# Weight products of a two-layer MLP behind windowed attention, regrouped into 2x2 blocks with seven block products

### What is the reference?

```python
# attention: batch 4, heads 8, seq 768, head_dim 64; chunks of 32 queries, 16 keys to the left, 8 to the right
scores = scale * np.matmul(q_c, k_full.transpose(0, 1, 3, 2))
scores = scores - np.max(scores, axis=-1, keepdims=True)
a = np.exp(scores)
a = a / (np.sum(a, axis=-1, keepdims=True) + 1e-09)
out[:, :, c_start:c_end] = np.matmul(a, v_full)
# first MLP
h = x @ w_in
g = h * np.clip(h + 3.0, 0.0, 6.0) / 6.0
x = g @ w_out
# second MLP
h = x @ w_in
g = np.maximum(0.01 * h, h)
return g @ w_out
```

### What does the change do?

Each of the four weight products is computed in 2x2 blocks by the Winograd form of Strassen's method, with seven block products in place of eight. The blocks are halves of the tokens of a batch (2 x 384), halves of the inner dimension and pairs of output tiles. GpSimd builds four sums of weight blocks, and VectorE four sums of activation blocks (`make_t`, `make_td`). Products that share a partial sum add up in the same PSUM bank: ScalarE copies the bank out (`snap`) between two products and VectorE adds another bank (`sum_block`, `d_add`). Weights are held as seven blocks in high and low parts, which fill SBUF so far that the hidden features no longer stay there. Each layer is two phases, "up" (first product, 4 batches of 8 chunks) and "down" (second product); the gated activations are written to DRAM (`g_dram`) by up and read back by down. Splitting of activations is now on operands of 768 elements per partition: 7 per batch in up, 28 per batch in down. Attention of the first batch, 12 groups, runs alone ahead of the first product; each later batch's attention is spread over the up phase of the batch before it. The mask is now two extra rows of q and k, so the scores' mask addition is gone. GpSimd no longer splits weights; ScalarE and VectorE do. Host layouts of inputs and output follow.

```diff
+SEQ = (1, 2, 6, 5, 7, 3, 4)
+O_SLOT = {op: i for i, op in enumerate(SEQ)}
+OFFSET = {op: 2 * i for i, op in enumerate(SEQ)}
+W_SLOT = {2: 0, 1: 1, 4: 2, 5: 3, 6: 4, 7: 5, 3: 6}
+A_, B_, C_, D_ = range(4)
+ROLE = {1: A_, 2: C_, 3: D_, 4: C_, 5: B_, 6: A_, 7: D_}
+T_OF = {7: 0, 5: 1, 6: 2, 4: 3}
+NB = 4
+CH = 8
+NJ = NB * CH
+UP = 7 * NJ
+UNITS_PER = 4
+U_SLOTS = 7 * (NJ - 1) + OFFSET[4] + 4
+SNAP1, SUM11, SNAP2, SNAP5, SUM22, SUM12 = 1, 3, 5, 7, 9, 11
+BEND = {11: 4, 22: 10, 12: 12, 21: 13}
+GATE = {11: 5, 22: 11, 12: 13, 21: 14}
+LEFT_BLOCKS = (22, 11, 12, 21)
...
+def down_order():
+    order = [(0, 2)]
+    for b in range(NB):
+        order += [(b, 1), (b, 3), (b, 6), (b, 7), (b, 5)] + ([(b + 1, 2)] if b + 1 < NB else []) + [(b, 4)]
     return order
...
+UNITS = [(b, op, u) for b, op in down_order() for u in range(UNITS_PER)]
+D_AT = {unit: n for n, unit in enumerate(UNITS)}
+ND = len(UNITS)
+RING = 7
+assert ND % RING == 0 and UP == len(U_AT) and len(G_AT) == 4 * NJ
...
+        w_hi = sb("w_hi", [P, CH, 7, 256], 0, F32R)
+        w_lo = sb("w_lo", [P, CH, 7, 256], W_BYTES, F32R)
+        o_hi = sb("o_hi", [P, 7, 2, TH], 2 * W_BYTES, F32R)
+        o_lo = sb("o_lo", [P, 7, 2, TH], 2 * W_BYTES + O_BYTES, F32R)
...
+        x = sb("x", [P, 2, KT, TH], R0)
+        t3 = sb("t3", [P, 2, TH], R0 + 12288)
+        t2 = sb("t2", [P, 2, TH], R0 + 15360)
+        probs_first = sb("probs_first", [P, PAIRS, KEYS], R0 + 12288)
...
+        G = sb("G", [P, 4, CH, TH], R0)
+        d4 = sb("d4", [P, 2, TH], R0 + 49152)
+        d1 = sb("d1", [P, 2, TH], R0 + 52224)
+        d2 = sb("d2", [P, 2, TH], R0 + 55296)
...
+        G_ROLE = {11: C_, 12: D_, 21: A_, 22: B_}
+        U_H = {11: lambda J: s1[:], 22: lambda J: s5[:], 12: lambda J: s2[J % 2][:], 21: lambda J: ps[:, J % 3, 0:TH]}
+        BANK_A, BANK_B, BANK_C, BANK_D = slice(0, 2), slice(2, 4), slice(4, 6), slice(6, 8)
+        def u_bank(J, op):
+            return {2: 3, 5: 4, 3: 4}.get(op, J % 3)
+        def d_bank(b, op):
+            if op == 4 and b == NB - 1:
+                return BANK_C
+            return {3: BANK_A, 1: BANK_B, 6: BANK_B, 5: BANK_B, 2: BANK_C, 7: BANK_D, 4: BANK_D}[op]
...
+            def store_g(m, J, blk):
+                n = g_index(m, J, blk)
+                sp.wait_ge(gated, n + 1)
+                sp.dma_start(g_dram[m, J // CH, G_ROLE[blk], J % CH], g[:, n % 4, :]).then_inc(g_stored[n % 4], 16)
+            def load_g(m, b, role, u):
+                sp.dma_start(g_block(b, role, u), g_dram[m, b, role, 2 * u:2 * u + 2].rearrange(
+                    "c p t -> p c t")).then_inc(g_loaded[(role + b) % 4][u], 16)
...
+                nc.gpsimd.tensor_tensor(w_sum[:, 0, :], raw[:, 3, :], raw[:, 2, :], ALU.add).then_inc(w_summed, 1)
+                nc.gpsimd.tensor_tensor(w_sum[:, 2, :], raw[:, 1, :], raw[:, 3, :], ALU.subtract).then_inc(w_summed, 1)
+                pool.wait_ge(w_summed, 4 * n + 1)
+                nc.gpsimd.tensor_tensor(w_sum[:, 1, :], w_sum[:, 0, :], raw[:, 1, :],
+                                        ALU.subtract).then_inc(w_summed, 1)
+                pool.wait_ge(w_summed, 4 * n + 3)
+                nc.gpsimd.tensor_tensor(w_sum[:, 3, :], raw[:, 0, :], w_sum[:, 1, :],
+                                        ALU.subtract).then_inc(w_summed, 1)
...
+            def u_product(m, J, op):
+                b, c = divmod(J, CH)
+                if b == 0:
+                    weights = {1: w01_ready, 2: w01_ready, 4: w2_ready}.get(op, wS_ready)
+                    pe.wait_ge(weights, CH * 2 * m + c + 1)
+                if c == 0:
+                    pe.wait_ge(o_ready, o_count_u(m, b, op))
+                if op == 1:
+                    if J >= 3:
+                        pe.wait_ge(gated, g_index(m, J - 3, 21) + 1)
+                    elif m == 1:
+                        pe.wait_ge(*((d_summed[12], NB) if J < 2 else (d_snapped[5], NB)))
+                elif op == 2:
+                    if J:
+                        pe.wait_ge(summed[11], NJ * m + J)
+                    elif m == 1:
+                        pe.wait_ge(d_snapped[5], NB)
+                elif op == 5:
+                    if J:
+                        pe.wait_ge(summed[12], NJ * m + J)
+                    elif m == 1:
+                        pe.wait_ge(d_summed[21], NB)
+                elif op == 6:
+                    pe.wait_ge(snapped1, NJ * m + J + 1)
+                elif op == 7:
+                    pe.wait_ge(snapped2, NJ * m + J + 1)
+                elif op == 3:
+                    pe.wait_ge(snapped5, NJ * m + J + 1)
                 else:
...
+                    pe.wait_ge(summed[22], NJ * m + J + 1)
                 n = 0
...
+                for e in range(2):
+                    wh, wl = (w[:, c, W_SLOT[op], e * P:(e + 1) * P] for w in (w_hi, w_lo))
+                    oh, ol = (o[:, O_SLOT[op], e, :] for o in (o_hi, o_lo))
+                    for wt, ot in ((wh, oh), (wh, ol), (wl, oh)):
+                        last = nc.tensor.matmul(ps[:, u_bank(J, op), 0:TH], wt, ot,
+                                                start=(n == 0 and op in (1, 2, 5)), stop=(n == 5), skip_group_check=True)
                         n += 1
...
+            def d_unit(m, n):
+                b, op, u = UNITS[n]
+                if u == 0:
+                    d_waits(m, b, op)
+                pe.wait_ge(o_ready, o_count_d(m, n))
+                fresh = op in (1, 2, 3, 7) or (op == 4 and b == NB - 1)
+                banks = d_bank(b, op)
+                for cc in range(2):
+                    c = 2 * u + cc
+                    if b == 0:
+                        weights = {1: w01_ready, 2: w01_ready, 4: w2_ready}.get(op, wS_ready)
+                        pe.wait_ge(weights, CH * (2 * m + 1) + c + 1)
+                    oh, ol = (o[:, n % RING, cc, :] for o in (o_hi, o_lo))
+                    for e in range(2):
+                        wh, wl = (w[:, c, W_SLOT[op], e * P:(e + 1) * P] for w in (w_hi, w_lo))
+                        for i, (wt, ot) in enumerate(((wh, oh), (wh, ol), (wl, oh))):
+                            last = nc.tensor.matmul(ps[:, banks.start + e, 0:TH], wt, ot,
+                                                    start=(fresh and c == 0 and i == 0),
+                                                    stop=(c == CH - 1 and i == 2), skip_group_check=True)
+                last.then_inc(d_done, 1)
...
+            for n in range(3):
+                scores(n)
+            for n in range(GPS):
+                turn(n)
+                if n + 3 < GPS:
+                    scores(n + 3)
+                mix(n)
+            for m in range(2):
+                up(m)
+                for n in range(ND):
+                    d_unit(m, n)
...
+            def snap1(m, J):
+                act.wait_ge(u_done, u_count(m, J, 1))
+                if J:
+                    act.wait_ge(gated, g_index(m, J - 1, 11) + 1)
+                nc.scalar.copy(s1[:], ps[:, J % 3, 0:TH]).then_inc(snapped1, 1)
+            def snap2(m, J):
+                act.wait_ge(u_done, u_count(m, J, 6))
+                if J >= 2:
+                    act.wait_ge(gated, g_index(m, J - 2, 12) + 1)
+                elif m == 1 and J == 1:
+                    act.wait_ge(y_stored[22], 16 * NB)
+                nc.scalar.copy(s2[J % 2][:], ps[:, J % 3, 0:TH]).then_inc(snapped2, 1)
...
+            def centre(n):
+                s = ps[:, score_bank(n), 0:PAIRS * KEYS].rearrange("p (a b) -> p a b", a=PAIRS)
+                dve.wait_ge(scored, n + 1)
+                if n >= 2:
+                    dve.wait_ge(centred, n - 1)
+                nc.vector.reduce_max(row_max[:, n % 2], s, AX_X).then_inc(max_ready, 1)
+                dve.wait_ge(max_ready, n + 1)
+                nc.vector.tensor_tensor(probs_of(n), s, row_max[:, n % 2].unsqueeze(2).to_broadcast(per_key),
                                         ALU.subtract).then_inc(centred, 1)
...
+            def low_u(m, b, op):
+                dve.wait_ge(o_hi_ready, o_count_u(m, b, op))
+                nc.vector.tensor_tensor(o_lo[:, O_SLOT[op]], u_source(op), o_hi[:, O_SLOT[op]].bitcast(F32),
+                                        ALU.subtract).then_inc(o_ready, 1)
+            def low_d(m, n):
+                b, op, u = UNITS[n]
+                dve.wait_ge(o_hi_ready, o_count_d(m, n))
+                nc.vector.tensor_tensor(o_lo[:, n % RING], g_block(b, ROLE[op], u), o_hi[:, n % RING].bitcast(F32),
+                                        ALU.subtract).then_inc(o_ready, 1)
...
+            def make_td(m, b, kind, u):
+                a, bb, c, d = (g_block(b, role, u) for role in (A_, B_, C_, D_))
+                if kind == 0:
+                    dve.wait_ge(g_loaded[(B_ + b) % 4][u], 16 * (NB * m + b + 1))
+                    nc.vector.tensor_tensor(d, d, bb, ALU.subtract).then_inc(t_made, 1)
+                elif kind == 1:
```

(282 more changed lines are left out.)

918 lines of the change are left out of this document (443 added, 475 removed).

### What does the profiler show before the change?

One profiled execution on the slowest core, in us unless ns is written; L12 is line 12 of the kernel. 1 busy time (PEld: TensorE's weight loads), 2 busy tenths in 40 slices (PEclk: granted clock), 3 DMA queues, 4 the chain that ended last, 5 costly groups with the idle time before them and its releaser, 6 DMA issues.

```text
span 1202.1 us, 19976 instructions
## 1 busy us (share of the span) xinstructions
PE 1181.0 (98%) x7872; PEld 1106.1 (92%) x7872; DVE 495.0 (41%) x1002; ACT 383.0 (32%) x780; POOL 113.3 (9%) x110
## 2 busy tenths in 40 slices
PE   5999999999999999999999999999999999999998
PEld 3999999999999999999999999999998999999997
DVE  6756464545535545455343323323232323333222
ACT  2553333333323333333332223222222323222222
POOL 5550000000000000000079400000000000000000
PEclk9999999999999999999999999999999999999999
DMA  7452222112112121121054201010100101010000
GB/s 227 141 149 84 62 68 83 45 51 86 46 39 90 53 71 45 51 86 30 21 147 151 69 1 53 1 53 0 52 0 0 52 0 52 0 53 1 27 1 27
DMA packets 53128, 68.16 MB, mean 57 GB/s; under 512 B 3904, under 2 KB 35136, under 8 KB 53056
## 3 DMA queue, kind: packets, MB, share of 16 engines
q1 hardware_dynamic: 53056, 67.12, 18.2%
HBM read 54.53 MB, written 12.58 MB: 56 GB/s over the span
## 4 chain that ended last, share of the span: by engine, by line
PE 93%; DVE 4%; ACT 1%; DMA 1%; issue 1%; POOL 0%; SPq 0%; ACTq 0%; DVEq 0%
PE ps_h L390 44%; PE ps_y L414 22%; PE ps_y L408 21%; PE ps_a L350 3%; PE ps_b L375 2%; PE ps_b L368 2%; DVE probs L597 1%; DVE g_lo L620 1%; DVE probs L584 0%; DMA w_raw<-in_moe_w_in 0%; DVE row_sum L593 0%; DVE row_max L582 0%; ACT w_hi L462 0%; DVE row_sum L591 0%; DVE probs L579 0%
## 5 line engine op out<-in xcount | busy, mean ns | idle before, releaser
L390 PE MATMUL ps_h<-x_hi,w_hi 128*128 128x384 f32 (+1 forms) x1088 | 361.8, 333 | 2.8 <-issue 1.9
L390 PE MATMUL ps_h<-x_hi,w_lo 128*128 128x384 f32 (+1 forms) x1088 | 356.0, 327 | 0.0
L390 PE MATMUL ps_h<-x_lo,w_hi 128*128 128x384 f32 (+1 forms) x1088 | 355.2, 326 | 0.0
L390 PEld LDWEIGHTS ps_h<-x_hi,w_hi 128*128 128x128 f32 x1088 | 205.5, 189 | 11.5 <-issue 1.3
L390 PEld LDWEIGHTS ps_h<-x_lo,w_hi 128*128 128x128 f32 x1088 | 205.6, 189 | 5.9 <-issue 1.1
L390 PEld LDWEIGHTS ps_h<-x_hi,w_lo 128*128 128x128 f32 x1088 | 205.4, 189 | 0.0
L620 DVE TENSOR_TENSOR g_lo<-act_f,g_hi 128x384 fp32r<-128x384 f32 (+1 forms) x272 | 153.9, 566 | 114.2 <-ACT g_hi L492 111.0
L615 DVE TENSOR_TENSOR act_f<-act_f,ps_h 128x384 f32<-128x384 f32 x128 | 70.9, 554 | 284.3 <-ACT act_f L486 284.3
L408 PE MATMUL ps_y<-g_hi,w_hi 128*128 128x384 f32 (+1 forms) x576 | 187.0, 325 | 0.9 <-POOL w_lo L339 0.6
L408 PE MATMUL ps_y<-g_hi,w_lo 128*128 128x384 f32 (+1 forms) x576 | 183.0, 318 | 0.0
L408 PE MATMUL ps_y<-g_lo,w_hi 128*128 128x384 f32 (+1 forms) x576 | 182.7, 317 | 0.0
(11 more groups left out here) (46 smaller groups left out, 773.8 us busy)
## 6 DMA issues: line engine op xcount, KB each, us to landing
q_T<-in_q_t SPq DMA_DIRECT2D x48, 256.0 KB, 3.0
k_T<-in_k_t SPq DMA_DIRECT2D x48, 192.0 KB, 3.6
v_win<-in_v_w SPq DMA_DIRECT2D x48, 192.0 KB, 2.7
w_raw<-in_moe_w_in SPq DMA_DIRECT2D x32, 256.0 KB, 2.9
w_raw<-in_moe_w_out SPq DMA_DIRECT2D x32, 256.0 KB, 2.7
q_T<-x SPq DMA_DIRECT2D x8, 768.0 KB, 5.7
out<-y_out SPq DMA_DIRECT2D x7, 768.0 KB, 4.0
x<-y_out SPq DMA_DIRECT2D x12, 384.0 KB, 3.4
```

Source lines behind the costliest of these rows:

```text
L390: last = nc.tensor.matmul(ps_h[:, t % H_BANKS, 0:cols.stop - cols.start], w, x[:, par, kt, cols], start=(n == 0), stop=(n == 3 * KT - 1))
```

### How fast was the old version?

| | |
|---|---|
| median of 3 runs | 1203.33 us |
| the profiled execution's own time | 1203.93 us |
| its span in the profile | 1202.1 us |
| TensorE matmul busy | 1181.0 us, 98%, 7872 instructions |
| TensorE weight load busy | 1106.1 us, 92% |
| VectorE busy | 495.0 us, 41% |
| ScalarE busy | 383.0 us, 32% |
| GpSimd busy | 113.3 us, 9% |
| DRAM read and written | 54.53 MB and 12.58 MB |
| granted TensorE clock | 1.00 over the span |

### Did it help?

The kernel now needs 5.6% less time.

The changed kernel took 1136.73 us, the median of 4 runs (1134.83 to 1140.18), against 1203.8 us before: a ratio of 0.9444, 95% interval 0.9428 to 0.9461, so 5.6% faster, 67 us. The profiled execution took 1137.01 us, with a span of 1135.2 us.

What follows compares the result with a forecast made beforehand. The prediction took TensorE to bound the kernel and summed start 55, products 915, attention inside the layer 63, stalls in layer one's up phase 55 and stalls elsewhere 7 to 1095 us, range 1055 to 1150.

Steps and rivals of the forecast that it cites:

- the stall terms: TensorE's waits: 50 to 60 us in layer one's up phase, about 10 elsewhere; 55 and 7 us in the sum.
- The products set the end; 5376 of them instead of 6144 cost 915 us.: Weight products on TensorE: at 170 ns per 384-column matmul, 915 us, 131 us less, all on the path.
- Attention of 12 groups alone delays the first product to 55 us.: Kernel start: 12 groups at 3.7 us of TensorE work each, plus the fill, take about 55 us, against 29.5 before.
- The other 36 groups cost 1.75 us each.: Attention inside the layer: 36 groups cost TensorE about 1.75 us each, 63 us.
- VectorE's load stalls TensorE 50 to 60 us in up 1 (55 in the sum).: Layer one's up phase: VectorE's 93 us in batch 0, 75 in batches 1 and 2, stall TensorE 50 to 60 us.
- Other phases and the passages between them lose about 10 us (7 in the sum): Outside layer one's up phase: TensorE stalls about 10 us more in the other phases and between them.
- the spill, the activations written to DRAM by an up phase and read back by the down phase, is hidden: Down phase: VectorE has 47 us of work per 57, the spill moves about 110 GB/s, expected to be hidden.
- The way to the other side: Rival for every phase: VectorE sets the pace, 30% over TensorE's 915 us, about 1310 us; slower was given 0.05.

### Why was the prediction right, and where its sum was off?

The main cause: TensorE sets the kernel's pace before and after, and the change takes one of eight block products from it. With an eighth block product put back into the new schedule the kernel took 1253.9 us instead of 1136.7, so its absence is worth 117 us. The new schedule by itself costs 50 us, the distance of those 1253.9 us from the 1203.8 before. The difference is the measured 67 us. Of what the schedule costs, two pieces are shown by runs: spreading a burst of loads gave back 24.2 us and leaving out the splits that make the weights' low parts on VectorE 14.7. A later start of the products is the third (58.9 us instead of 29.5), less some 16 us for eight groups of attention that no longer run between them (at the 2.04 us each took there); this last piece is read from the traces alone. The pieces don't add up to the 50 exactly: the two runs had seven products, where TensorE's waits cost about 16 us more than with eight (133 us of product time bought 117). The other parts of the change, the mask as extra rows of q and k and the new layouts, were not run alone.

The forecast was 1095 us, within 1055 to 1150; the time, 1136.7, lies inside, 42 above it. That the stall terms came out near their sum is partly luck: the forecast had 20 us too much in up 1 and 29 too little elsewhere. Step by step, against the span of 1135.2 (up 1 and up 2 are the up phases of the first and second layer):

- *The products set the end; 5376 of them instead of 6144 cost 915 us.* The mechanism held: the down phases ran without idle time, at 233.75 and 234.75 us. The size was off by 17 us. The 170 ns for each came from whole percents of the chain of waits; the distance of matmul starts in the trace was 173.3 ns, and 5376 of them are 932 us. It would have been read directly from the timeline before, where the 384-column products of one block start 173 to 174 ns apart.
- *Attention of 12 groups alone delays the first product to 55 us.* It was 58.9.
- *The other 36 groups cost 1.75 us each.* They cost 2.04, 73 us instead of 63: the shares of three lines in the chain, again only whole percents.
- *VectorE's load stalls TensorE 50 to 60 us in up 1 (55 in the sum).* Mis-sized and partly misplaced. VectorE was indeed nearly full in the first batch (89.0 of 98.1 us) but had room in the second (67.1 of 85.0 us, where the forecast had 75 of 79). All of up 1 lost 35 us beyond products and attention, and a good third of that was a burst of loads: with it spread, up 1 was 13.7 us shorter. With VectorE's 74 us of weight splits left out, the whole kernel gained 14.7 us.
- *Other phases and the passages between them lose about 10 us (7 in the sum), and the spill, the activations written to DRAM by an up phase and read back by the down phase, is hidden.* This is the step that failed. Up 2, the down phases beyond their products and the tail lost 36 us. In the down phases the spill was hidden as forecast, at 116 to 127 GB/s. But its first loads were issued as a burst of 12 just before each down phase; the weight load behind them took 9.6 and 10.0 us to land, ScalarE waited for it with a snapshot (its copy of a PSUM bank) behind it in its program, and TensorE stood 9.2 us in up 1 and 9.3 in up 2. With these loads spread over the up phase the kernel took 1112.6 us, 24.2 less. The average rate said nothing of that. At the start of up 2 TensorE stood another 9.2 us in three waits for snapshots, and before them ScalarE had waited 5.2 and 2.5 us for GpSimd's weight sums and 6.7 us for a weight load; no run was aimed at these.

Those terms are 17 + 4 + 10 - 20 + 29 = 40 us, the distance from 1095 to the span of 1135.2.

Stalls also cost more than they last. The changed kernel's granted clock stood at half for 44.4 us after 64 us, in six stretches at or behind a stall of TensorE (at 71, 351, 399, 641, 846 and 893 us). TensorE was busy 29.6 us of them, at 320 ns for each 384-column matmul instead of 173, which is an estimated 14 us lost. With the burst spread and the splits left out in one kernel, four stretches with 13.7 us were left. 320 ns are 384 columns at 1.2 GHz, the low level.

The Trainium skill, "TensorE: Matmul & The Clock Gate", section "Back-to-back issue gap", gives N/2.4 GHz plus 2.5 ns as the gap of an isolated matmul of N columns at the high level, an estimate of 162.5 ns for 384 columns. The trace shows 173.3 between the starts here and the measurement decides: by that formula the products would have come out 58 us cheaper than they did.

In the burst the time from issue to landing grew from 3.3 us for the first of the twelve loads to 9.2 for the last; the weight load issued behind them at 345.1 us landed at about 354.7, with 338 GB/s moved from 343 to 357 us, where such a load took 3.8 us in the median. The Trainium skill, "DMA: Bandwidth & Descriptors", section "Queues, rings and completion order", says that a DMA engine consumes the descriptors of one ring in order. The trace agrees: all these loads went out through one queue, and they landed in the order of their issue.

The way to the other side, VectorE pacing every phase at about 1310 us, did not come. TensorE was idle for 2.3 of the 85 us of a middle batch and never in the down phases, and with an eighth product's 33.3 us added to each phase, the up phases grew by 25 us each and the down phases by 32.5. An engine that only waited for VectorE would have had room for that work.

### What carries over to other kernels?

A saving in the engine that sets the pace is worth its full size only where that engine never waits (32.5 of 33.3 us in the down phases, 25 in the up phases); price the new schedule's start, phase changes and end one by one, since average loads hide them. When a transfer that many things wait for shares a queue with bulk prefetch, issue the prefetch in small pieces behind it: the bytes were the same and the difference was 24 us. And take the price of a matmul from the distance between starts in the timeline, not from whole percents of the chain.

### What did the runs show of the hardware?

During the 50 us of attention alone, TensorE never reached the high clock level although it was busy 19.8 of 20 us between 20 and 40 us. Four transposes of a group took 1.09 us there and 0.60 at 283 us. The clock column shows 1.00 for that stretch, but it has no record before 64.1 us: the product matmuls from 58.9 us on start 320 ns apart, and 173 only from 64 us on. So a group cost TensorE about 3.35 us alone (two turns below start that far apart) and 2.04 between products, which makes attention in front of the products dearer than the same attention among them. The timeline of the changed kernel, turns of four transposes alone and one between products:

```profile
34.49 1.09 PE L501 MATMUL ps<-ident,probs 128*96 128x128 f32 x4 [0.17 <-DVE probs L845]
...
37.84 1.09 PE L501 MATMUL ps<-ident,probs 128*96 128x128 f32 x4
...
52.30 1.09 PE L501 MATMUL ps<-ident,probs_first 128*96 128x128 f32 x4
...
283.50 0.60 PE L501 MATMUL ps<-ident,probs 128*96 128x128 f32 x4
```
